# Routed experts: 19 slots of 256 tokens become 12 slots of 256 and 7 of 128

**Trace summary.** How to read it: one execution, slowest core, us unless ns; L and a number is a source line. 1 busy time by engine, 2 the same in 40 slices (tenths; PEclk the granted TensorE clock), 3 DMA queues, 4 the chain that set the end, 5 groups by cost and what they waited for, 6 DMA issues and landing times.

```text
span 2360.2 us, 43063 instructions
## 1 busy us (share of the span) xinstructions
PE 2249.2 (95%) x18100; PEld 2086.9 (88%) x18100; DVE 1021.7 (43%) x1831; ACT 611.9 (26%) x1021; POOL 105.2 (4%) x106
## 2 busy tenths in 40 slices
PE   4889999999999999999999999999999996899998
PEld 4789889988999998999899899899999886899998
DVE  7575556245333232323333233233333325666664
ACT  2322222321111111111111111111111112566664
POOL 0000000000000000000000000000000000222221
PEclk7699999999999999999999999999999996899999
DMA  8544543240000000000000000000000113656651
GB/s 283 181 125 136 140 129 100 85 155 27 1 27 1 28 27 1 27 1 27 28 1 27 1 27 16 13 27 1 1 1 1 27 27 122 214 200 232 225 195 61
DMA packets 153378, 173.92 MB, mean 74 GB/s; under 512 B 82124, under 2 KB 113008, under 8 KB 153218
## 3 DMA queue, kind: packets, MB, share of 16 engines
q1 hardware_dynamic: 145186, 158.90, 20.9%
q0 software_dynamic: 4864, 12.20, 1.4%
q10 hardware_dynamic: 3168, 0.39, 0.1%
HBM read 145.50 MB, written 28.71 MB: 74 GB/s over the span
## 4 chain that ended last, share of the span: by engine, by line
PE 90%; DVE 5%; DMA 2%; SPq 1%; issue 1%; ACT 1%; POOL 0%; POOLq 0%; DVEq 0%; ACTq 0%
PE psA L1502 21%; PE psH L1517 15%; PE psB L1502 8%; PE psB L1517 7%; PE psY L1517 7%; PE psY L1611 7%; PE psH L1399 4%; PE psA L1598 4%; PE psB L1598 3%; PE psY L1414 3%; PE psA L1283 3%; PE psB L1372 1%; PE psB L1382 1%; SPq L398 1%; DVE products L950 1%
## 5 line engine op out<-in xcount | busy, mean ns | idle before, releaser
L1502 PE MATMUL psA<-X,wh 128*128 128x512 f32 x1440 | 456.1, 398 | 6.0 <-DVE wl L1099 4.1
L1106 DVE SCALAR_TENSOR_TENSOR hl<-psA,hh 128x512 fp32r<-128x512 f32 x240 | 166.0, 692 | 648.3 <-ACT hh L774 648.2
L774 ACT ACTIVATE hh<-psA 128x512 fp32r<-128x512 f32 x240 | 143.5, 598 | 855.7 <-PE psA L1502 855.7
L1502 PEld LDWEIGHTS psA<-X,wh 128*128 128x128 f32 x1440 | 270.9, 191 | 53.0 <-issue 7.5
L1502 PE MATMUL psA<-X,wl 128*128 128x512 f32 x720 | 288.0, 400 | 0.0
L1517 PE MATMUL psH<-wh,hh 128*128 128x384 f32 x672 | 228.7, 340 | 0.0
L1517 PE MATMUL psH<-wh,hl 128*128 128x384 f32 x672 | 227.5, 339 | 0.0
L1517 PE MATMUL psH<-wl,hh 128*128 128x384 f32 x672 | 226.0, 336 | 0.0
L1106 DVE SCALAR_TENSOR_TENSOR hl<-psB,hh 128x512 fp32r<-128x512 f32 x96 | 66.5, 693 | 277.6 <-ACT hh L774 277.6
L1502 PE MATMUL psB<-X,wh 128*128 128x512 f32 x576 | 179.2, 392 | 0.0
L1230 DVE TENSOR_TENSOR vl<-vs,vh 128x768 fp32r<-128x768 f32 x152 | 145.1, 957 | 58.5 <-ACT vh L811 57.0
(11 more groups left out here) (235 smaller groups left out, 4240.0 us busy)
## 6 DMA issues: line engine op xcount, KB each, us to landing
vs<-v_d SPq DMA_DIRECT2D x38, 768.0 KB, 6.1
vs<-v_d SPq DMA_DIRECT2D x19, 1536.0 KB, 12.1
ws<-w_d SPq DMA_DIRECT2D x28, 768.0 KB, 6.1
kT<-kT_d SPq DMA_DIRECT2D x17, 512.0 KB, 4.2
qT<-qT_d SPq DMA_DIRECT2D x15, 512.0 KB, 5.0
a_scratch<-an SPq DMA_DIRECT2D x12, 512.0 KB, 3.5
kq<-kn_d SPq DMA_DIRECT2D x6, 768.0 KB, 6.1
vn<-vn_d SPq DMA_DIRECT2D x12, 384.0 KB, 4.2
```

Of the source, the lines that this page charges most:

```text
L774: act.activation(hh[kk % 3][:, :], ps_h[kk % (2 if last else 3)], ACT.Relu).then_inc(hh_ready, 1)
L1106: dve.scalar_tensor_tensor(hl[b][:, :], ps_h[bank], 0.0, hh[b][:, :].bitcast(F32), ALU.max, ALU.subtract).then_inc(hl_ready, 1)
L1502: mm = pe.matmul(to, a[half][:, c, col], X[:, 2 * g:2 * g + 2, b, c, :], start=(n == 0), stop=(n == 3 * KC - 1))
```

**Timings so far.**

| | before |
|---|---|
| median of three runs | 2361.52 us |
| profiled execution, own time | 2361.99 us |
| its span | 2360.2 us |
| granted TensorE clock, mean | 0.964 |
| TensorE (PE) busy | 2249.2 us, 95% |
| VectorE (DVE) busy | 1021.7 us, 43% |
| ScalarE (ACT) busy | 611.9 us, 26% |

**Task.**

```python
def _moe2_ref(x, expert_emb, tau, w1, w2):      # x 3072 x 384, 8 experts, F = 1024
    xn = x / (np.linalg.norm(x, axis=-1, keepdims=True) + 1e-06)
    en = expert_emb / (np.linalg.norm(expert_emb, axis=-1, keepdims=True) + 1e-06)
    logits = xn @ en.T / tau
    expert_idx = np.argmax(logits, axis=1)
    ...
    gate_w = probs[np.arange(N), expert_idx]
    for e in range(E):
        mask = expert_idx == e
        h = np.maximum(x[mask] @ w1[e], 0.0)
        out[mask] = gate_w[mask, None] * (h @ w2[e])
```

**Modification.** Seven slots, the odd ones from 3 to 15, have 128 tokens. An expert's tokens, now rounded up to 128, are given pairs of 128-token tiles in big slots and at most one single tile. Singles go to small slots and, when these are used up, to big ones. The operations on tokens of a small slot are cut to width 128; the weights and their splitting stay. The number of slots stays 19, and the table `who` has 31 columns instead of 38.

```diff
-MAXS = N // SLOT
-NSLOT = MAXS + E - 1
+MAXS = N // P
+NSLOT = 19
+SMALL = [i % 2 == 1 and 3 <= i <= 15 for i in range(NSLOT)]
...
+NTAB = ST * NBIG + NSMALL
...
-                def routed_hidden(i, par, f):
+                def routed_hidden(i, par, small, f):
                     k = KF * i + f
+                    w = P if small else SLOT
...
-                            mm = pe.matmul(ps_g[f % 4], a[par][:, c, f * P:(f + 1) * P], b[par][:, c, :], start=(n == 0), stop=(n == 3 * KC - 1))
+                            mm = pe.matmul(ps_g[f % 4][:, 0:w], a[par][:, c, f * P:(f + 1) * P], b[par][:, c, 0:w],
+                                           start=(n == 0), stop=(n == 3 * KC - 1))
...
-                def routed_give(i, par, f):
+                def routed_give(i, par, small, f):
...
-                    for s in range(ST):
+                    for s in range(1 if small else ST):
...
                 with pe.Fori(*LOOP) as n:
                     slot(2 * n, 0, False, True, (True, n + 2))
                     slot(2 * n + 1, 1, True, False, (False, ST * (n + 2)))
```

On VectorE the routing chain gets more steps. Ahead of the experts of the slots:

```diff
+                pairs = cnt[:, :, :].rearrange("p e (k b) -> p e k b", b=2)[:, :, :, 1]
+                own = cs[2]
+                dve.tensor_reduce(own[:, 0, :], pairs, AX.X, ALU.add).then_inc(rt, 1)
...
+                chain(rt, dve.scalar_tensor_tensor(own[:, 1, :], own[:, 0, :], -2.0, own[:, 1, :], ALU.mult, ALU.add))
...
+                chain(rt, dve.tensor_reduce(es[:, :], se[:, :, :], AX.X, ALU.add))
...
+                chain(rt, dve.scalar_tensor_tensor(ef[:, :], es[:, :], float(E), ef[:, :], ALU.is_ge, ALU.mult))
+                chain(rt, dve.tensor_tensor(ef[:, :], ef[:, :], es[:, :], ALU.add))
```

and ahead of the places of the tokens, in place of one shift, one mask and two casts:

```diff
+                for i, (shift, bits) in enumerate(((0, 127), (7, 31), (12, 15), (16, 15), (20, 15))):
+                    dve.tensor_scalar(part_i[:, i, :], posi[:, :], shift, bits, ALU.logical_shift_right, ALU.bitwise_and).then_inc(rt, 1)
...
+                chain(rt, dve.tensor_copy(part_f[:, :, :], part_i[:, :, :]))
...
+                chain(rt, dve.tensor_tensor(spot[:, :], spot[:, :], pair_count, ALU.add))
+                chain(rt, dve.tensor_tensor(tilef[:, :], tilef[:, :], spot[:, :], ALU.subtract))
+                chain(rt, dve.scalar_tensor_tensor(tilef[:, :], single[:, :], 0.0, tilef[:, :], ALU.is_ge, ALU.mult))
+                chain(rt, dve.tensor_tensor(tilef[:, :], tilef[:, :], spot[:, :], ALU.add))
```

More of the change, by code:

```diff
@@ L42 @@
 ST = SLOT // P
-MAXS = N // SLOT
-NSLOT = MAXS + E - 1
+MAXS = N // P
+NSLOT = 19
+SMALL = [i % 2 == 1 and 3 <= i <= 15 for i in range(NSLOT)]
+NSMALL = sum(SMALL)
+NBIG = NSLOT - NSMALL
+ORDER = [sum(SMALL[j] == SMALL[i] for j in range(i)) for i in range(NSLOT)]
+COLUMN = [ST * NBIG + ORDER[i] if SMALL[i] else ST * ORDER[i] for i in range(NSLOT)]
+NTAB = ST * NBIG + NSMALL
+LOOP = (2, 8)
 PLACED = 6
@@ L47 @@
 NALL = 2 * (E - 1) * NT
-NTAB = NSLOT * ST
-CONSTS = [("ident", P), ("before", P), ("later", C), ("steps", MAXS), ("slots", NSLOT), ("down", E),
+CONSTS = [("ident", P), ("before", P), ("later", C), ("steps", MAXS), ("slots", NSLOT), ("small", NSLOT), ("singles", NSLOT), ("down", E),
           ("place", P), ("tiles", NTAB), ("token", NT)]
@@ L103, in constants @@
     made = {"ident": p == q, "before": p < q, "later": (p % C) < np.arange(C)[None, :],
-            "steps": np.broadcast_to(SLOT * np.arange(MAXS), (P, MAXS)),
-            "slots": np.broadcast_to(np.arange(NSLOT), (P, NSLOT)),
+            "steps": np.broadcast_to(P * np.arange(MAXS), (P, MAXS)),
+            "slots": np.broadcast_to(COLUMN, (P, NSLOT)),
+            "small": np.broadcast_to(-1.0 * np.array(SMALL), (P, NSLOT)),
+            "singles": np.broadcast_to([ORDER[i] if SMALL[i] else N for i in range(NSLOT)], (P, NSLOT)),
             "down": np.broadcast_to(E - np.arange(E), (P, E)),
@@ L219, in build @@
         cu = [keep(f"cu{i}", [P, NT, E]) for i in range(2)]
-        cs = [keep(f"cs{i}", [P, E]) for i in range(3)]
+        cs = [keep(f"cs{i}", [P, 2, E]) for i in range(3)]
+        thr, es = keep("thr", [P, NSLOT]), keep("es", [P, NSLOT])
         mxs, gate, posf = (keep(n, [P, NT]) for n in ("mxs", "gate", "posf"))
@@ L224, in build @@
         se, ef = keep("se", [P, NSLOT, E]), keep("ef", [P, NSLOT])
-        posi, posq = keep("posi", [P, NT], I32), keep("posq", [P, NT], I32)
-        tilef, placef = keep("tilef", [P, NT]), keep("placef", [P, NT])
+        posi = keep("posi", [P, NT], I32)
+        part_i, part_f = keep("part_i", [P, 5, NT], I32), keep("part_f", [P, 5, NT])
+        tilef, single, spot = keep("tilef", [P, NT]), keep("single", [P, NT]), keep("spot", [P, NT])
         who, gates = keep("who", [P, NTAB], I32), keep("gates", [P, NTAB])
@@ L334, in over, with tokens_of @@
             return v.unsqueeze(2).to_broadcast([P, NJ, n])
+        def tokens_of(i, par):
+            return sum(1 if SMALL[j] else ST for j in range(par, min(i, NSLOT), 2))
         def piece(t, q):
@@ L584, in gather @@
                         pool.wait_ge(xt_done, i - 1)
-                    for s in range(ST):
+                    for s in range(1 if SMALL[i] else ST):
+                        u = COLUMN[i] + s
                         pool.indirect_dma_start(xg[par][:, s, :], None, x2_dram,
-                                                bass.IndirectOffsetOnAxis(who[:, ST * i + s:ST * i + s + 1], 0)).then_inc(xg_in[par], 16)
+                                                bass.IndirectOffsetOnAxis(who[:, u:u + 1], 0)).then_inc(xg_in[par], 16)
                 def scatter(i):
-                    for s in range(ST):
+                    for s in range(1 if SMALL[i] else ST):
+                        u = COLUMN[i] + s
                         pool.wait_ge(yo_ready, ST * i + s + 1)
-                        pool.indirect_dma_start(out, bass.IndirectOffsetOnAxis(who[:, ST * i + s:ST * i + s + 1], 0), yo[i % 2][:, s, :], None,
+                        pool.indirect_dma_start(out, bass.IndirectOffsetOnAxis(who[:, u:u + 1], 0), yo[i % 2][:, s, :], None,
                                                 bounds_check=N - 1, oob_is_err=False).then_inc(y_out[i % 2], 16)
@@ L818, in _, with features, give_small, give_big @@
                 act.wait_ge(gates_ready, 1)
-                def features(i, par):
+                def features(i, par, small):
+                    w = P if small else SLOT
                     act.wait_ge(xt_done, i + 1)
[L823 to L836, removed]
+                    act.activation(xgh[par][:, :, 0:w], ps_t[:, :, 0:w], ACT.Copy).then_inc(xgh_ready, 1)
+                def give_small(i, par, stored, u):
+                    act.wait_ge(y_out[par], 16 * stored)
+                    act.wait_ge(m2_done, KF * (i + 1))
+                    act.activation(yo[par][:, 0, :], ps_o[0], ACT.Copy, scale=gates[:, bass.ds(u, 1)]).then_inc(yo_ready, ST)
+                def give_big(i, par, stored, u, firsts):
+                    if reached(stored, 1):
+                        act.wait_ge(y_out[par], 16 * stored)
+                    act.wait_ge(yo_done, firsts)
+                    act.activation(yo[par][:, 0, :], ps_o[0], ACT.Copy, scale=gates[:, bass.ds(u, 1)]).then_inc(yo_ready, 1)
+                    act.wait_ge(m2_done, KF * (i + 1))
+                    act.activation(yo[par][:, 1, :], ps_o[1], ACT.Copy, scale=gates[:, bass.ds(u + 1, 1)]).then_inc(yo_ready, 1)
+                def slot(i, n, par, small, before, next_small):
+                    w = P if small else SLOT
                     for f in range(KF):
@@ L842, in slot @@
                             act.wait_ge(m2_done, k - 3)
-                        act.activation(gh[f % 4][:, :], ps_g[f % 4], ACT.Relu).then_inc(gh_ready, 1)
+                        act.activation(gh[f % 4][:, 0:w], ps_g[f % 4][:, 0:w], ACT.Relu).then_inc(gh_ready, 1)
                         if f == 0 and before:
-                            give(i - 1, *before)
-                        if after:
-                            split_piece(i + 1, *after, f)
+                            before()
@@ L848, in slot, with give_of @@
+                        if next_small is not None:
+                            split_piece(i + 1, n + par, 1 - par, f)
                             if f == 5:
-                                features(i + 1, after[1])
+                                features(i + 1, 1 - par, next_small)
+                def give_of(i):
+                    if SMALL[i]:
+                        give_small(i, i % 2, tokens_of(i, i % 2), COLUMN[i])
+                    else:
+                        give_big(i, i % 2, tokens_of(i, i % 2), COLUMN[i], i + 1 - sum(SMALL[:i]))
@@ L851, in _, with slot_of @@
+                def slot_of(i):
+                    slot(i, i // 2, i % 2, SMALL[i], (lambda: give_of(i - 1)) if i else None, SMALL[i + 1] if i < NSLOT - 1 else None)
                 for f in range(KF // 2, KF):
                     if f == KF // 2 + 2:
-                        features(0, 0)
```

(99 more changed lines are left out.)

28 lines of the change are left out of this document (14 added, 14 removed).

**Estimate beforehand.** TensorE was taken to set the routed stage's time, with VectorE not binding. 2361.5 us, less 36 for seven small slots, plus 3.5 for routing, gave 2329; predicted 2330 us, range 2314 to 2386.

**Effect.** Run time went down by 1.0%.

The changed kernel took 2338.09 us (median of four runs, 2335.09 to 2342.16) against 2362.5 us for the kernel before (2361.46 to 2366.57, four runs): 24.4 us less, a ratio of 0.9895 with a 95% interval of 0.9875 to 0.9914. The forecast was 2330 us, so 7 of the 31.5 us forecast did not come.

The account below looks back on a forecast made before the run.

Parts of the forecast that it names:

- a narrow hidden matmul doesn't halve: Small slot's hidden block on TensorE: each 128-column matmul takes 110 ns, against 120 ns now and 60 ns if halved.
- The forecast's way to a faster kernel: Small slot: hidden matmuls do halve, VectorE binds near 11.5 us, total near 2320 us; no separate chance given.
- The strongest way to slower: Small-slot 128-column matmuls lose the one-pass rate, cost 185 to 215 ns; kernel 2370 to 2385 us; almost four in ten.
- the small slot's saving: Routed stage: a small slot costs 12.7 us instead of about 17.6; seven slots give 7 x 5.1 = 36 us.
- VectorE must split the next weights in the small slot, together under 12.0 us, so it doesn't bind: Small slot on VectorE: eight weight pieces, eight subtractions and one more of 0.957 stay under 12.0 us, below the 12.7 us slot.
- The routing: Serial on VectorE: some 22 more small operations, each under 0.34 us, less narrower table matmuls; charged 3.5 us.
- the table matmuls with 62 columns instead of 76: Routing stage on TensorE: 7 columns fewer per half, counted as a small unsized deduction within the 3.5 us routing charge.

**Why the gain was 24 us and not 32.**

The main cause of the gain: in seven of 19 slots each output block issues three matmuls with their weight loads instead of six, and the transposes of one 128-token tile go. A pair is a big and a small slot in a row. With the output blocks alone narrowed the pair fell from 35.09 to 31.5 us; with everything else narrowed and the output blocks left full it fell only to 34.37 us and the kernel stayed where it was (2362.15 us, ratio 0.9995 with an interval of 0.9984 to 1.0006). Together it is 30.67 us, and seven pairs give 31 us.

Point by point:

- That a narrow hidden matmul doesn't halve was right, and so was its size. The forecast took 110 ns for 128 columns, from the transposes that stood 108 ns apart, where half of 120 ns would have been 60. With blocks of 256, 192, 128 and 64 columns in one slot, a hidden and an output block together took 2.11, 2.05, 2.05 and 2.05 us: a floor of about 111 ns per matmul with its load. A kernel that halves the columns of nine loads and nine matmuls gets next to nothing for it. The forecast's way to a faster kernel, that they do halve and VectorE then sets the small slot's time, near 2320 us in all, falls with this.
- The strongest way to slower, that fp32r matmuls of 128 columns lose their one-pass rate and cost 185 to 215 ns, is refuted by the same traces: nine take 0.95 us. Its price was not sound either. The lower end scaled plain fp32 matmuls by their columns, and 48 of those took 10.54 us with 76 columns and 10.52 us with 62; no row gives the upper end.
- The term that was mis-sized is the small slot's saving, forecast as 5.1 us a pair, 36 us in all; it was 4.42 us, 31 us in all. (The forecast's own terms, 4.2 us for output matmuls, 0.33 for transposes and 0.7 for hidden ones, add up to 5.2 us, and leave 12.4 us for a small slot, not the 12.7 it states.) The shortfall has two parts. On TensorE itself 4.86 us is what can be had (35.09 less 30.23 us, the pair without any wait), 0.24 us a pair or 1.7 us in all below the 5.1. A narrow hidden and output block take 1.53 us together, near the forecast 0.99 + 0.52; but two full ones take 2.11 us and not 2.13, and the full hidden block with the last narrow output block behind it still takes about 1.67 us. The other part is a wait.
- The step that failed is "VectorE must split the next weights in the small slot, together under 12.0 us, so it doesn't bind". The bound on the sum held (eight pieces of 0.96 us, eight low parts of 0.285 and one subtraction of 0.97 come to 10.9 us) and the conclusion was wrong; ScalarE, whose work stands ahead of VectorE's, had no term in the forecast at all. At the entrance ScalarE has two evictions of 0.58 us of the big slot before and then a split of 0.84 us, VectorE a piece of 0.96 us behind that split, and the low part of the second block behind the piece; TensorE, whose blocks now take 1.53 instead of 2.1 us, comes back for it earlier and waits. With one of the two evictions moved to VectorE the pair fell from 30.67 to 30.23 us and TensorE no longer waited: the wait costs 0.44 us a pair, 3.1 us in all. Moving the weight pieces one block later only carried the wait along (pair 30.61 us with two pieces in the last block, 30.63 with two in the third), because a block has no room for a second piece.
- The routing was sized well: forecast 3.5 us; the stretch from the last dense hidden matmul to the first transposes took 45.3 to 46.4 us in four traces with the old routing, 50.4 in the changed kernel's first trace, and 48.8 to 49.1 in eight further ones with its routing in the same place, so some +3 us on the mean and +4 in the first pair of traces. One item in it was wrong: the table matmuls with 62 columns instead of 76 took 10.52 us against 10.54, where the forecast had counted on a little less.
- The rest of the 7 us isn't explained by the change. In the profiled pair of executions the dense stage began 4.9 us later; over all traces that start lay between 519 and 527 us, and neither adding the new constants to the old kernel nor taking them out of the changed one moved the time beyond its interval. Behind the last matmul 1.2 us less passed (10.3 to 9.1 us), the cause of which stays open.

The sum of the first pair of traces: -31.2 + 4.0 + 4.9 + 0.4 - 1.2 = -23.1 us, the difference of the spans.

**What to carry to other kernels.**

Count matmuls with their weight loads, not columns, where each has its own load and streams no more than about 200 columns: here nine fp32r matmuls took as long at 192 as at 64. A smaller token tile pays through the matmuls it drops, so narrow the side where tokens are the stationary operand and expect next to nothing of the side where they stream. When one engine's work per step shrinks, walk the chain of the other engines' queue order at the seams between steps; a sum of busy time below the step's length doesn't exclude a wait there, and half a microsecond there can be removed by moving one operation to another engine rather than by reordering. Read a gain of one per cent from the stage that changed, with its period in the trace, because the stages ahead of it wander by as much as a quarter of it.

**What was not expected of the hardware.**

An fp32r matmul with its own 128-column weight load took about 111 ns at full clock at 64, 128 and 192 columns alike (2.05 us for a hidden and an output block at each width), and 118 to 120 ns at 256. Plain fp32 matmuls of the routing table took 219 to 220 ns each at half clock (48 in 10.52 and 10.54 us) with 62 and with 76 columns. And the gather of slot 0's last tile, 3.13 us in the changed kernel while the DMA engines moved 137 GB/s, took 5.86 us while they moved 382 GB/s, with the weight loads beside it, in the kernel that works out the slots' experts later.
